# A three-stage fp32r kernel: the first MLP in six chunks of 384 tokens in place of eight of 288

## What was changed

A chunk is now a third of a batch (192 tokens) from each of two batches: 384 tokens, six chunks. Its features are loaded in two pieces of two feature blocks each into one buffer, `x_half`, that lies where the two stage buffers of the weights were; the second piece waits until the first has been split. The first chunk has a buffer of its own in attention's space (`x_raw0`) and is loaded once the last head pair's queries and keys have been transposed. Each load and store is in two transfers, one for each batch. The chunk's result has its buffer (`x2_sb`) in the space of the raw output weights, the last chunk's in that of the split ones (`x2_last`), and the second MLP's weights wait for the stage buffers and for that space.

```diff
@@ -25,7 +25,8 @@
     HS = S // 2
     DM, DF = w_in.shape
     KT, FT = DM // P, DF // P
-    CH = S // 2
+    THIRD = S // 3
+    CH = 2 * THIRD
     CHUNKS = B * S // CH
     DF2 = w2_in.shape[1]
     FT2 = DF2 // P
...
@@ -97,13 +98,21 @@
         halves = place(top, "halves", [P, 1])
         stats = place(top, "stats", [P, 8, 4])
         g_sb = place(top, "g_sb", [P, FT2])
-        stage = [place(top, f"stage{i}", [P, 512]) for i in range(RING)]
+        stage_room = ExitStack()
+        stage = [place(stage_room, f"stage{i}", [P, 512]) for i in range(RING)]
+        stage_room.close()
+        x_half = place(top, "x_half", [P, 2, CH])
+        place(top, "gap_s", [P, RING * 512 - 2 * CH])
 
 
         early = ExitStack()
         wi_h = place(early, "wi_h", [P, KT, DF], F32R)
         wi_l = place(early, "wi_l", [P, KT, DF], F32R)
         raw_room = ExitStack()
+        x2_room = ExitStack()
+        place(x2_room, "gap_x", [P, FT * DM - KT * CH])
+        x2_sb = place(x2_room, "x2_sb", [P, KT, CH])
+        x2_room.close()
         wo_raw = place(raw_room, "wo_raw", [P, FT, DM])
 
 
@@ -129,16 +138,18 @@
         att.close()
 
 
+        first = ExitStack()
+        place(first, "gap_f", [P, 2 * KT * CH])
+        x_raw0 = place(first, "x_raw0", [P, KT, CH])
+        first.close()
         mlp = ExitStack()
 
-        x_raw = place(mlp, "x_raw", [P, KT, CH])
-        x_h = place(mlp, "x_h", [P, 2, KT, CH], F32R)
-        x_l = place(mlp, "x_l", [P, 2, KT, CH], F32R)
+        x_parts = place(mlp, "x_parts", [P, 2, 2, KT, CH], F32R)
+        x_h, x_l = x_parts[:, :, 0, :, :], x_parts[:, :, 1, :, :]
         half_relu = place(mlp, "half_relu", [P, 2, CH])
         gate = place(mlp, "gate", [P, 2, CH])
         act_h = place(mlp, "act_h", [P, 4, CH], F32R)
         act_l = place(mlp, "act_l", [P, 4, CH], F32R)
-        x2_sb = place(mlp, "x2_sb", [P, KT, CH])
 
         wo_h = place(mlp, "wo_h", [P, FT, DM], F32R)
         wo_l = place(mlp, "wo_l", [P, FT, DM], F32R)
...
+        x2_last = place(late, "x2_last", [P, KT, CH])
         late.close()
         early.close()
         w2_stack = ExitStack()
...
@@ -240,6 +250,10 @@
         def contracted_at(m):
             return PER_CHUNK * (m // FT) + (m % FT + 1 if m % FT < FT - 1 else PER_CHUNK)
 
+
+        def x2_home(d):
+
+            return x2_last if isinstance(d, int) and d == BODIES2 else x2_sb
 
         def is_first(d, e):
             return isinstance(d, int) and d == 0 and e == 0
@@ -319,38 +333,50 @@
                 load_v(BODIES1 - 1, e)
             load_wo(0)
 
-            def load_x(d, e):
-
+            def load_x0():
                 for r in range(2):
-                    need(sp, x_stored[r], 64, d, 16 + 64)
-                sp.dma_start(x_raw[:, :, :],
-                             x_dram[bass.ds(d * KT, KT), :, CH * e:CH * (e + 1)]
-                             .rearrange("t p n -> p t n")).then_inc(x_loaded, 16)
+                    sp.wait_ge(x_stored[r], 16 + 128)
+                for b in range(2):
+                    sp.dma_start(x_raw0[:, :, THIRD * b:THIRD * (b + 1)],
+                                 x_dram[KT * b:KT * (b + 1), :, 0:THIRD].rearrange("t p n -> p t n"))\
+                        .then_inc(x0_loaded, 16)
+
+            def load_x(d, e, u):
+
+                need(sp, x_split, 4 * KT, d, 2 * KT * (e - 1) + 4 * u)
+                for b in range(2):
+                    at = KT * (2 * e + b) + 2 * u
+                    sp.dma_start(x_half[:, :, THIRD * b:THIRD * (b + 1)],
+                                 x_dram[at:at + 2, :, bass.ds(d * THIRD, THIRD)].rearrange("t p n -> p t n"))\
+                        .then_inc(x_loaded, 16)
 
             def load_body2(d):
                 for e in range(2):
                     if isinstance(d, int) and e == 0:
                         continue
-                    if isinstance(d, int):
-                        sp.wait_ge(x0_lo, KT)
-                    need(sp, x_split, 4 * KT, d, 2 * KT * (e - 1))
-                    load_x(d, e)
+                    for u in range(2):
+                        load_x(d, e, u)
 
             sp.wait_ge(q_split, 4 * PAIRS)
             sp.wait_ge(k_split, 4 * PAIRS)
-            load_x(0, 0)
+            sp.wait_ge(qk_turned, UNITS * PAIRS)
+            load_x0()
+            sp.wait_ge(w1_lo, 2 * W1_PIECES)
+            for r in range(2):
+                sp.wait_ge(x_stored[r], 16 + 16 * 2 * BODIES1)
             bodies(sp, BODIES2, load_body2)
+            sp.wait_ge(x_split, 2 * KT * (CHUNKS - 1))
             for i in range(W2_PIECES):
                 load_w2(i)
 
             def load_y(d, t):
                 need(sp, y_split, 2 * FULL, d, 2 * (t - 1))
-                need(sp, x2_stored, 32, d, 32)
+                sp.wait_ge(x2_stored, 32 * (CHUNKS - 1 if isinstance(d, int) and d == 0 else CHUNKS))
                 half = slice(t * P, (t + 1) * P)
                 sp.dma_start(y_raw[:, t % 2, :, :], x2_dram[d, :, :, half].rearrange("t p n -> p t n"))\
                     .then_inc(y_loaded[t % 2], 16)
 
-            sp.wait_ge(x_split, 2 * KT * (CHUNKS - 1))
+            sp.wait_ge(hidden, FT * (CHUNKS - 1))
             for t in range(2):
                 load_y(0, t)
 
@@ -484,7 +510,7 @@
 
             def x0_part(t):
                 pool.wait_ge(x0_hi, t + 1)
-                lo(x_l[:, 0, t, :], x_raw[:, t, :], x_h[:, 0, t, :], x0_lo)
+                lo(x_l[:, 0, t, :], x_raw0[:, t, :], x_h[:, 0, t, :], x0_lo)
 
             def body(d):
                 for e in range(2):
@@ -526,11 +552,11 @@
 
 
             def split_x(d, e, t):
-                need(pool, x_loaded, 32, d, 16 * (e + 1))
+                need(pool, x_loaded, 128, d, 64 * (e - 1) + 32 * (t // 2 + 1))
                 need(pool, hidden, STEPS, d, FT * (e - 1))
-                hi(x_h[:, e, t, :], x_raw[:, t, :], x_split)
+                hi(x_h[:, e, t, :], x_half[:, t % 2, :], x_split)
                 need(pool, x_split, 4 * KT, d, 2 * (KT * (e - 1) + t) + 1)
-                lo(x_l[:, e, t, :], x_raw[:, t, :], x_h[:, e, t, :], x_split)
+                lo(x_l[:, e, t, :], x_half[:, t % 2, :], x_h[:, e, t, :], x_split)
 
             def lo_act(d, m):
                 need(pool, act_hi, STEPS, d, m + 1)
@@ -550,6 +576,8 @@
                 n = DF2 // 512
                 at = (slice(None), i // n, slice(i % n * 512, i % n * 512 + 512))
                 p = W1_PIECES + i
+                if 512 * (i + 1) > KT * DF2 - KT * CH:
+                    pool.wait_ge(x2_stored, 32 * (CHUNKS - 1))
                 pool.wait_ge(stage_loaded[p % RING], 16 * (p // RING + 1))
                 hi(w2i_h[at], stage[p % RING][:, :], stage_split)
                 pool.wait_ge(stage_split, 2 * i + 1)
...
@@ -724,10 +752,10 @@
             def step(d, m):
                 if m % FT == 2 and lives(d, m // FT - 1, 2, CHUNKS):
                     c = m // FT - 1
-                    need(dve, x2_stored, 32, d, 16 * c)
+                    need(dve, x2_stored, 64, d, 32 * c)
                     for t in (2, 3):
                         need(dve, contracted, 2 * PER_CHUNK, d, PER_CHUNK * c + FT + t)
-                        dve.tensor_copy(x2_sb[:, t, :], x2_bank[t][:, 0:CH]).then_inc(x2_copied_v, 1)
+                        dve.tensor_copy(x2_home(d)[:, t, :], x2_bank[t][:, 0:CH]).then_inc(x2_copied_v, 1)
                 if lives(d, m, STEPS, FT * CHUNKS):
                     r = m % 2
                     need(dve, relued, STEPS, d, m + 1)
@@ -923,9 +949,11 @@
                 c = m // FT - 1
                 need(act, x2_copied_a, 4, d, 2 * c + 2)
                 need(act, x2_copied_v, 4, d, 2 * c + 2)
-                at = CH * (c % 2)
-                act.dma_start(x2_dram[d + c // 2, :, :, at:at + CH].rearrange("t p n -> p t n"), x2_sb[:, :, :])\
-                    .then_inc(x2_stored, 16)
+                src = x2_home(d)
+                for b in range(2):
+                    act.dma_start(x2_dram[2 * (c % 2) + b, :, :, bass.ds((d + c // 2) * THIRD, THIRD)]
+                                  .rearrange("t p n -> p t n"),
+                                  src[:, :, THIRD * b:THIRD * (b + 1)]).then_inc(x2_stored, 16)
 
             def step(d, m):
                 if isinstance(d, int) and d == 0 and m < FT:
...
@@ -963,11 +991,11 @@
             for m in range(-TILES, ATT_TAIL):
                 slot(BODIES1, m)
                 if m == X_AT:
-                    act.wait_ge(x_loaded, 16)
+                    act.wait_ge(x0_loaded, 32)
                     act.wait_ge(qk_turned, UNITS * PAIRS)
                 if X_AT <= m < X_AT + KT:
                     t = m - X_AT
-                    act.activation(x_h[:, 0, t, :], x_raw[:, t, :], ACT.Copy).then_inc(x0_hi, 1)
+                    act.activation(x_h[:, 0, t, :], x_raw0[:, t, :], ACT.Copy).then_inc(x0_hi, 1)
                 if m == 4:
                     step(0, 0)
```

(16 more changed lines are left out.)

## The program it belongs to

```python
scores = scale * np.matmul(q, k.transpose(0, 1, 3, 2))
thresh = np.max(scores, axis=-1, keepdims=True) - tau
scores = np.where(scores >= thresh, scores, -1e9)
...
x = attn_out.transpose(0, 2, 1, 3).reshape(B * S, H * D)      # 2304 x 512
# first MLP: w_in 512 x 2048, w_out 2048 x 512
h = x @ w_in
g = np.where(h >= 1, h, np.where(h <= -1, 0.0, (h + 1) ** 2 / 4))
x = g @ w_out
# second MLP: w_in 512 x 1024, w_out 1024 x 512
h = x @ w_in
solu = h * softmax(h)
ln = (solu - mean) / np.sqrt(var + 1e-06) * g_ln
return ln @ w_out
```

## Baseline

| what | value |
|---|---|
| median of 3 runs | 953.46 us (952.5 to 954.01) |
| the profiled execution | 953.85 us, its span 952.0 us |
| TensorE matmul (PE) busy | 928.8 us, 98% of the span |
| VectorE, ScalarE, GpSimd busy | 53%, 45%, 52% |
| TensorE in the chain that ended last | 94% of the span |
| `expand` of the first MLP (line 1177) in that chain | 21% of the span |
| granted TensorE clock, mean | 0.999 |

### Its profile

How to read it: one execution, slowest core, us unless ns; L and a number is a source line. 1 busy time by engine, 2 the same in 40 slices (tenths; PEclk the granted TensorE clock), 3 DMA queues, 4 the chain that set the end, 5 groups by cost and what they waited for, 6 DMA issues and landing times.

```text
span 952.0 us, 19986 instructions
## 1 busy us (share of the span) xinstructions
PE 928.8 (98%) x6400; PEld 827.6 (87%) x6400; DVE 501.0 (53%) x1178; ACT 430.6 (45%) x826; POOL 495.3 (52%) x777
## 2 busy tenths in 40 slices
PE   5999999999999999999999999999999999999998
PEld 4777777777777799999999999999999888888886
DVE  5888888888888455323232323232344544444443
ACT  4777777777777544323232323232324422222221
POOL 6888788888885487333333242333473333333330
PEclk9999999999999999999999999999999999999999
DMA  5435544444333100000000001020033111111101
GB/s 136 127 99 145 135 108 119 133 129 126 97 110 106 45 2 26 26 25 25 27 25 26 25 3 46 0 70 2 11 102 111 59 45 45 44 44 44 44 23 34
DMA packets 62646, 60.67 MB, mean 64 GB/s; under 512 B 13328, under 2 KB 54288, under 8 KB 62608
## 3 DMA queue, kind: packets, MB, share of 16 engines
q1 hardware_dynamic: 51152, 46.02, 17.4%
q10 hardware_dynamic: 11456, 14.16, 4.4%
HBM read 36.18 MB, written 14.16 MB: 53 GB/s over the span
## 4 chain that ended last, share of the span: by engine, by line
PE 94%; ACT 2%; DVE 1%; issue 1%; POOL 0%; DMA 0%; ACTq 0%; SPq 0%; POOLq 0%; DVEq 0%
PE rows_ps L1177 21%; PE rows_ps L1233 10%; PE bank_d L1112 9%; PE rows_ps L1129 9%; PE turn_a L1092 7%; PE turn_a L1197 5%; PE turn_b L1197 5%; PE bank_d L1197 5%; PE bank_c L1197 5%; PE bank_d L1255 5%; PE bank_c L1255 5%; PE bank_c L1080 2%; PE turn_b L1097 2%; PE turn_a L1243 1%; PE turn_b L1243 1%
## 5 line engine op out<-in xcount | busy, mean ns | idle before, releaser
L430 POOL TENSOR_TENSOR act_l<-gate,act_h 128x288 fp32r<-128x288 f32 x128 | 103.2, 806 | 224.0 <-ACT act_h L955 224.0
L735 DVE TENSOR_TENSOR gate<-rows_ps,half_relu 128x288 f32<-128x288 f32 x128 | 58.6, 458 | 264.4 <-ACT half_relu L951 264.4
L1177 PE MATMUL rows_ps<-x_h,wi_h 128*128 128x288 f32 x512 | 151.7, 296 | 0.0
L1177 PE MATMUL rows_ps<-x_h,wi_l 128*128 128x288 f32 x512 | 151.2, 295 | 0.0
L1177 PE MATMUL rows_ps<-x_l,wi_h 128*128 128x288 f32 x512 | 150.6, 294 | 0.0
L955 ACT ACTIVATE act_h<-gate 128x288 fp32r<-128x288 f32 x128 | 57.0, 445 | 153.9 <-PE bank_d L1197 89.9
L675 DVE SCALAR_TENSOR_TENSOR probs<-rows_ps,thresh,probs 128x576 f32<-128x576 f32 x144 | 117.4, 815 | 16.9 <-ACT probs L864 16.6
L864 ACT ACTIVATE probs<-rows_ps,row_max 128x576 f32<-128x576 f32 x144 | 106.8, 742 | 34.5 <-DVE row_max L669 33.7
L669 DVE TENSOR_REDUCE row_max<-rows_ps 128x1 f32<-128x576 f32 x144 | 107.9, 752 | 24.7 <-PE rows_ps L1129 21.3
L1129 PE MATMUL rows_ps<-k_t,q_t 128*128 128x288 f32 x640 | 115.7, 316 | 3.8 <-DVE q_t L657 2.3
L951 ACT ACTIVATE half_relu<-rows_ps,halves 128x288 f32<-128x288 f32 x128 | 63.9, 499 | 119.2 <-PE rows_ps L1177 118.9
(11 more groups left out here) (138 smaller groups left out, 2076.1 us busy)
## 6 DMA issues: line engine op xcount, KB each, us to landing
q_t<-q_t SPq DMA_DIRECT2D x30, 320.0 KB, 4.4
stage<-in_moe_w_in SPq DMA_DIRECT2D x24, 256.0 KB, 3.0
x_raw<-x_scratch SPq DMA_DIRECT2D x8, 576.0 KB, 3.9
x_scratch<-x_sb ACTq DMA_DIRECT2D x8, 576.0 KB, 3.1
q_raw<-in_q SPq DMA_DIRECT2D x16, 256.0 KB, 2.6
k_raw<-in_k SPq DMA_DIRECT2D x16, 256.0 KB, 2.6
v_raw<-in_v SPq DMA_DIRECT2D x16, 256.0 KB, 2.7
wo_raw<-in_moe_w_out SPq DMA_DIRECT2D x8, 512.0 KB, 3.8
```

What stands on the lines that cost most here:

```text
L430: pool.tensor_tensor(dst, src, rounded.bitcast(F32), ALU.subtract).then_inc(done, 1)
L1177: ins = pe.matmul(rows_ps[:, 0, m % 2, 0:CH], w[:, t, P * f:P * f + P], x[:, e, t, :], start=(i == 0), stop=(i == len(jobs) - 1))
```

## A guess before measuring

The prediction took TensorE to bound the kernel in the first MLP. From 953.5 us it took off 8.8 for saved matmuls and added 0.5 for the first load and transitions: 945.2 us, range 942.8 to 948.5.

## On the chip

New time over old: 0.9901, so faster.

The changed kernel takes 943.86 us (median of 4 runs, 943.05 to 944.20) against 953.74 us for the kernel before, run with it: a ratio of 0.9901 with a 95% interval of 0.9889 to 0.9913, or 9.9 us less. The profiled execution took 944.0 us, its span is 942.2 us; that of before is 952.0 us.

What follows compares the result with a forecast made beforehand.

Steps and rivals of the forecast that it cites:

- the fixed share of 768 matmuls: First MLP: total columns stay the same; each matmul saved also saves 11.3 ns that it costs whatever its width.
- a line through the steps: Matmul times at 288 and 512 columns give 0.422 ns a column plus 11.3 ns, so 173.4 ns at 384.
- saving of 8.8 us: First MLP: eight chunks of 16 steps at 3.19 us, 408.3 us, become six of 16 at 4.16, 399.5 us.
- the wider work of the other engines: First MLP steps: GpSimd's remainder grows from 806 to about 1,075 ns of 4.16 us; engines keep the same share.
- the loads of a chunk's features in two halves: Between chunks: second half issued after step 5, split from step 8, some 12 us later; a load landed in 3.9 us.
- the later load of the first chunk: Attention's end: load waits for the last q and k transposes, a few tiles before ScalarE needs it.
- The 0.5 us set aside for the transitions: Allowance of 0.5 us for the first chunk's later load, about 1 us more GpSimd splitting, and the two transitions.
- a first load that comes late: With late halves or stage buffers, part of the slower case: stalls of 3.9 us each, about 964 us; slower 0.04.

## Review

### Why the prediction was right

**The main cause.** The prediction had the whole gain as the fixed share of 768 matmuls saved, on a path that TensorE alone sets. The first MLP is bound by TensorE, and a matmul of 288 columns came every 132.9 ns, one of 384 columns every 173.3 ns (3.190 and 4.160 us for the 24 matmuls of a step, of which a chunk has 16). That is 0.421 ns for a column and about 11.7 ns for each matmul at either width. The change streams the same columns in 2,304 matmuls in place of 3,072: 128 x 3.190 - 96 x 4.160 = 9.0 us less, of the 9.9 us measured (953.74 to 943.86 us, ratio 0.9901, 0.9889 to 0.9913). That it is mainly the count of matmuls and not the count of chunks was shown both ways: with the eight old chunks and 2,304 matmuls of 384 columns (a fourth of either product left out, so that the columns stay the same) the kernel took 946.3 us; with the six new chunks and 3,072 matmuls of 288 columns (the product of the remainders added) it took 951.3 us; the kernel before took 953.4 us beside both.

**The pace at 384 columns.** The prediction drew a line through the steps of the first MLP (288 columns, 132.9 ns) and the second (512 columns, 227.5 ns) and read 173.4 ns off it; 173.3 was measured. Its saving of 8.8 us came out as 9.0, mostly by rounding the step. The Trainium skill (TensorE: Matmul & The Clock Gate, "Back-to-back issue gap") has columns / 2.4 + 2.5 ns for single matmuls and 131 ns for 512 columns in a stream with weight loads. This trace agrees with neither: 227.5 ns at 512 columns, 173.3 at 384 and 132.9 at 288, with a weight load for each matmul, are 12.9 to 14.2 ns above columns / 2.4. The granted clock was 1.00, both before and after the change, in each of the windows from 325 to 740 us in which it was read.

**Nothing new on the path of the first MLP.** The prediction put three things beside the path: the wider work of the other engines, the loads of a chunk's features in two halves (two feature blocks each), and the later load of the first chunk. For the first two that held: the waits of TensorE's matmuls from 320 to 760 us are 0.6 us in all, as before, and the steps from the fifth to the last keep 4.160 us. The halves had room. From the timelines of the kernel after (start us, us, engine, line, operation), one chunk's splitting:

```profile
615.08 0.51 POOL L453 TENSOR_SCALAR x_parts<-x_half 128x384 fp32r<-128x384 f32 x1
615.67 1.01 POOL L456 TENSOR_TENSOR x_parts<-x_half,x_parts 128x384 fp32r<-128x384 f32 x1
...
627.56 0.51 POOL L453 TENSOR_SCALAR x_parts<-x_half 128x384 fp32r<-128x384 f32 x1
```

The first half is split at 616.7 us, the second is then issued by 617.4 and lands in 2.5 to 2.7 us, and GpSimd takes it up at 627.6, some 7.5 us after it is there.

**The first load was closer than the prediction said.** The prediction gave the load of the first chunk's features 3.9 us and a few tiles of slack, beside the path. Its second transfer took 7.3 us, beside other traffic, there was no slack, and in the kernel after the chain that ended last runs through it. The chain of waits, and of the timeline of ScalarE the first rounding of the features:

```profile
298.81 7.32 DMA x_raw<-x_scratch
...
306.15 0.02 ACT x_parts L998
```

```profile
306.15 0.52 ACT L998 ACTIVATE x_parts<-x_raw 128x384 fp32r<-128x384 f32 x1 [0.23 <-DMA x_raw<-x_scratch]
```

ScalarE waited 0.23 us for it. The first matmuls of the MLP started at 320.05 us, against 320.35 before, so the MLP began no later than before. This step of the prediction was wrong, and that no loss came of it was in part luck: a first load that comes late was among the ways to a slower kernel that the prediction named. One two or three microseconds later was not tried.

**The 0.5 us set aside for the transitions was not needed, and some 0.9 us more came back.** The time was 1.3 us under the 945.2 us predicted. Part of the 0.9 us can be seen: at the start of the last chunk the kernel before had one step of 3.53 us in place of 3.19 (its chain goes from 684.40 to 691.12 us in two steps). Of that chain, there:

```profile
687.07 1.01 DVE gate L738
...
688.17 0.06 ACT act_h L955
...
688.52 0.70 ACT x_sb L946 x2
...
689.27 0.66 PE turn_a L1197 x3
```

The timelines of VectorE and GpSimd of the kernel before, there:

```profile
687.07 0.99 DVE L738 SCALAR_TENSOR_TENSOR gate<-half_relu,gate 128x288 f32<-128x288 f32 x1
...
690.26 1.52 DVE L738 SCALAR_TENSOR_TENSOR gate<-half_relu,gate 128x288 f32<-128x288 f32 x1
```

```profile
686.45 1.29 POOL L430 TENSOR_TENSOR w2i_l<-stage,w2i_h 128x512 fp32r<-128x512 f32 x1
...
690.17 1.30 POOL L430 TENSOR_TENSOR w2i_l<-stage,w2i_h 128x512 fp32r<-128x512 f32 x1
```

And of the kernel after, at the start of its last chunk:

```profile
662.75 0.56 DVE L766 SCALAR_TENSOR_TENSOR gate<-half_relu,gate 128x384 f32<-128x384 f32 x1
```

```profile
661.54 1.29 POOL L456 TENSOR_TENSOR w2i_l<-stage,w2i_h 128x512 fp32r<-128x512 f32 x1
```

In the kernel before, the gate's second operation, 0.46 us at the median, took 0.99 and 1.52 us and ended 0.3 us after GpSimd's subtraction each time (the second at 690.26 + 1.52, the subtraction at 690.17 + 1.30 us). The chain leads from the first of the two over ScalarE's rounding and its copies out of the sum banks to TensorE, which went on at 689.27 us, 0.34 late; the second, at 690.26, came after the stop. It is TensorE's weight load that waited there (0.3 us), so the waits of its matmuls above do not have it. The Trainium skill (SBUF — State Buffer, "Who interferes with whom") says that a VectorE instruction with two SBUF inputs contends with a GpSimd instruction that reads SBUF; these rows agree. In the changed kernel, with steps of 4.16 us, the same subtraction is over as the gate's second operation begins (661.54 + 1.29 = 662.83 against 662.75 us); the gate takes 0.56 us there, and the stop is gone. That the subtraction's place caused the stop is read from the rows; no run moved it. Another 0.3 us lies before the first `expand` of the first MLP, in attention. The rest, and whether the 0.9 us stands outside of the runs' spread, stays open.

### What to carry to other kernels

Where TensorE runs without gaps, read the pace of matmuls from the distance between starts at two widths in the same trace; the line through them prices a change of width to a few tenths of a microsecond, while the lengths of single matmuls in the profile, 296 ns at 288 columns and 335 at 384, would have put the gain of this change at over 100 us. Widening the moving operand pays the fixed share of every matmul saved, here 12 ns each between 288 and 384 columns, as long as the loads and buffers that the wider chunk needs stay off the path. Check each of them for the slack in time that it really has: the first load of this change was to have a few tiles of slack and came 0.2 us late for the engine that reads it.

### What was unexpected of the hardware

Narrow matmuls cost more than the line through the wide ones. Cutting eight of a step's 24 matmuls from 384 columns into two of 192 made the kernel 42.2 us slower, about 113 ns for each narrow matmul and its effect on the next, where the line has 92. Attention's transposes of 128 columns run at 110 ns (four in 0.44 us). Every matmul has its own weight load, and the rows point to it: between 340 and 700 us no two weight loads start closer together than 108 ns in any of the five kernels. With the narrow matmuls two gaps of 108 to 112 ns stand at each narrow pair; with 384 columns throughout, all are 173 ns or more. The Trainium skill (TensorE: Matmul & The Clock Gate, "LDWEIGHTS (loading the stationary operand)") has columns / 1.2 ns for a weight load, which makes an estimate of 107 ns for 128. The distance between starts agrees with it, though the record of one load lasts 0.19 us here, and no run parted the load from the matmul. At 288 columns, the width before, matmuls were only 25 ns above those 108.

One pass of a longer loop cost a stop. With 32 matmuls in a step in place of 24, TensorE had 1.70 us of "issue" once (288 columns) and 1.41 us (384 and 192), each where the loop over chunks turns, and the changed kernel has none there. The profile's queue of instruction loads (q8) shows a difference: with the longer body it went on in the loop's second pass, six blocks of 16 KB between 600 and 700 us with 288 columns and seven with 192, while the changed kernel loaded none from 580 to 735 us and the kernel before none from 523 to 745. In both longer kernels one such block was loaded about 1 us ahead of the stop, at 591.6 and 613.4 us. So the longer body was loaded again for its second pass, and the shorter ones were not; that the stop is a wait for that load fits, but was not tested.
